# Rotated queries and keys transposed in two row tiles of 64 tokens from the eighth chunk on

### What is the reference?

```python
for t in range(S):
    ar, ai = (a_re_n[:, :, t, :, None], a_im_n[:, :, t, :, None])
    new_re = ar * S_re - ai * S_im
    new_im = ar * S_im + ai * S_re
    kv = np.einsum('bhd,bhe->bhde', k[:, :, t], v[:, :, t])
    S_re, S_im = (new_re + kv, new_im)
    y[:, :, t] = np.einsum('bhd,bhde->bhe', q[:, :, t], S_re)
...
h = x @ w_in                                  # first MLP
g = np.maximum(0.01 * h, h)
x = (g @ w_out).astype(np.float32)
h = x @ w_in                                  # second MLP, its own weights
g = np.where(h > 0.0, h, alpha * (np.exp(np.minimum(h, 0.0)) - 1.0))
return (g @ w_out).astype(np.float32)
```

### What was edited?

For chunks m = 7 to 23 each 128-token transpose of a head becomes two, of tokens 0 to 63 and 64 to 127. The first writes 64 columns of `even`, the second 64 columns of `odd`, so that a bank now holds one half of the tokens of all eight heads. All 16 transposes are issued together and counted once; the copies to `qd` and `kd` write 64 tokens of eight heads instead of 128 tokens of four, and both wait for all transposes. The transposes of the keys and the scores now wait for both copies ahead of them.

```diff
+    def tiled(m):
+        return m >= LEAD - 1
...
-                    act.wait_ge(cols_made, 4 * m + 2 * i + half + 1)
+                    act.wait_ge(cols_made, 4 * m + 2 * i + (2 if tiled(m) else half + 1))
...
-                    sc.copy(dst[:, 4 * half:4 * half + 4].rearrange("d h t -> d (h t)"), bank[0:D2, :]).then_inc(done, 1)
+                    if tiled(m):
+                        sc.copy(dst[:, :, half * HT:(half + 1) * HT], split(bank[0:D2, :], H)).then_inc(done, 1)
+                    else:
+                        sc.copy(dst[:, 4 * half:4 * half + 4].rearrange("d h t -> d (h t)"), bank[0:D2, :]).then_inc(done, 1)
...
-                        if used(m) and half == 1:
+                        if used(m) and (half == 1 or tiled(m)):
                             pe.wait_ge(masked, 2 * used(m))
                             if m > 2:
                                 pe.wait_ge(sum_ready, sums_before(m))
                     else:
-                        pe.wait_ge(q_out, 2 * m + half + 1)
-                    for h in range(4):
-                        ins = tr(bank[0:D2, h * P:(h + 1) * P],
-                                 rot[:, i, 4 * half + h].rearrange("p r d -> p (r d)"), ident[:])
-                    ins.then_inc(cols_made, 1)
+                        pe.wait_ge(q_out, 2 * m + (2 if tiled(m) else half + 1))
+                    if not tiled(m):
+                        for h in range(4):
+                            ins = tr(bank[0:D2, h * P:(h + 1) * P],
+                                     rot[:, i, 4 * half + h].rearrange("p r d -> p (r d)"), ident[:])
+                        ins.then_inc(cols_made, 1)
+                    elif half == 0:
+                        for h in range(H):
+                            cols = rot[:, i, h].rearrange("p r d -> p (r d)")
+                            for r, bank in enumerate(halves(m)):
+                                rows = slice(r * HT, (r + 1) * HT)
+                                ins = tr(bank[0:D2, h * HT:(h + 1) * HT], cols[rows], ident[rows, rows])
+                        ins.then_inc(cols_made, 2)
...
-                    pe.wait_ge(k_out, 2 * m + half + 1)
+                    pe.wait_ge(k_out, 2 * m + (2 if tiled(m) else half + 1))
```

More of the change, by code:

```diff
@@ L29, in fused @@
     E, D2, HP = H * D, 2 * D, H // 2
-    DA, DP = 32, 64
+    DA, DP, HT = 32, 64, P // 2
     DB = D - DA
```

### What does the profiler show before the change?

The page is one execution under the profiler, slowest core; times in us unless marked ns, Lnnn a source line. Parts: engine busy times, 40 slices in busy tenths (PEclk is TensorE's granted clock), DMA queues, the critical chain, the costliest instruction groups (busy, mean ns, idle before and its releaser), DMA issues.

```text
span 1040.1 us, 19276 instructions
## 1 busy us (share of the span) xinstructions
PE 999.0 (96%) x7566; PEld 896.6 (86%) x7566; DVE 674.2 (65%) x1361; ACT 575.9 (55%) x1089; POOL 3.5 (0%) x22
## 2 busy tenths in 40 slices
PE   1789999999999999999999999999999999999998
PEld 1678999988888888888888999999999999999997
DVE  7998988887778777777744476545444444444443
ACT  8987877777777777667652365333333233332322
POOL 1000000000000000000000000000000000000000
PEclk8899999999999999999999999999999999999999
DMA  7554332422222232223100244001010010010000
GB/s 151 103 125 103 70 55 46 79 39 39 62 39 40 39 70 41 45 40 84 39 1 1 91 129 138 1 1 62 1 61 1 1 61 1 23 39 1 31 1 34
DMA packets 163762, 51.65 MB, mean 50 GB/s; under 512 B 139217, under 2 KB 159825, under 8 KB 163665
## 3 DMA queue, kind: packets, MB, share of 16 engines
q1 hardware_dynamic: 163664, 50.35, 21.6%
HBM read 40.89 MB, written 9.44 MB: 48 GB/s over the span
## 4 chain that ended last, share of the span: by engine, by line
PE 90%; DVE 7%; issue 1%; ACT 1%; DMA 0%; SPq 0%; DVEq 0%; ACTq 0%
PE ph L867 37%; PE acc L887 33%; PE even L887 5%; PE even L949 2%; PE odd L949 2%; PE even L957 2%; PE odd L957 2%; PE even L979 1%; PE odd L1006 1%; PE chain L899 1%; PE even L988 1%; PE even L983 1%; PE even L992 1%; DVE qk L681 1%; PE chain L919 1%
## 5 line engine op out<-in xcount | busy, mean ns | idle before, releaser
L373 ACT CAST g_hi<-gf 128x512 fp32r<-128x512 f32 (+2 forms) x208 | 122.4, 588 | 217.1 <-PE even L887 128.9
L867 PE MATMUL ph<-x_hi,w_lo 128*128 128x512 f32 (+2 forms) x624 | 235.3, 377 | 0.0
L867 PE MATMUL ph<-x_lo,w_hi 128*128 128x512 f32 (+2 forms) x624 | 234.9, 376 | 0.0
L867 PE MATMUL ph<-x_hi,w_hi 128*128 128x512 f32 (+2 forms) x624 | 233.9, 375 | 0.0
L365 ACT ACTIVATE gx<-ph 128x512 f32<-128x512 f32 (+2 forms) x208 | 117.7, 566 | 158.2 <-PE ph L867 157.7
L570 DVE TENSOR_TENSOR g_lo<-gf,g_hi 128x512 fp32r<-128x512 f32 (+2 forms) x208 | 134.6, 647 | 106.6 <-ACT g_hi L373 106.1
L867 PEld LDWEIGHTS ph<-x_hi,w_lo 128*128 128x128 f32 x624 | 118.0, 189 | 19.0
L867 PEld LDWEIGHTS ph<-x_lo,w_hi 128*128 128x128 f32 x624 | 118.1, 189 | 16.7
L867 PEld LDWEIGHTS ph<-x_hi,w_hi 128*128 128x128 f32 x624 | 118.2, 189 | 16.2
L887 PE MATMUL acc<-g_hi,w_hi 128*128 128x512 f32 (+2 forms) x336 | 129.1, 384 | 0.4 <-DVE g_lo L570 0.2
L887 PE MATMUL acc<-g_hi,w_lo 128*128 128x512 f32 (+2 forms) x336 | 121.4, 361 | 0.0
(11 more groups left out here) (217 smaller groups left out, 1509.5 us busy)
## 6 DMA issues: line engine op xcount, KB each, us to landing
wraw<-in_moe_w_out SPq DMA_DIRECT2D x32, 192.0 KB
gate<-in_a_re SPq DMA_DIRECT2D x24, 192.0 KB, 4.1
gate<-in_a_im SPq DMA_DIRECT2D x24, 192.0 KB, 4.1
qk<-in_q SPq DMA_DIRECT2D x24, 192.0 KB, 3.1
qk<-in_k SPq DMA_DIRECT2D x24, 192.0 KB, 3.7
rot<-hidden SPq DMA_DIRECT2D x6, 768.0 KB, 5.9
out<-res SPq DMA_DIRECT2D x5, 768.0 KB, 4.3
wraw<-in_moe_w_in SPq DMA_DIRECT2D x48, 64.0 KB
```

What stands on the lines that cost most here:

```text
L373: sc.copy(gs[0][:, n % 2, 0:size], gf[:, n % 2, 0:size]).then_inc(g_hi, 1)
L867: ins = mm(ph[n % 2][:, 0:size], ws[hi][:, j, 0, kc * P:(kc + 1) * P], xs[lo][:, T % 2, kc, 0:size], start=i == 0, stop=i == KC * len(PART ...
```

### What were the times without the change?

| | before |
|---|---|
| time, median of 3 | 1040.92 us (1040.51 to 1042.99) |
| profiled execution | 1041.8 us, span 1040.1 us |
| TensorE busy | 999.0 us, 96% |
| VectorE busy | 674.2 us, 65% |
| ScalarE busy | 575.9 us, 55% |
| chain that ended last | 90% TensorE, 7% VectorE |

### What happened to the run time?

Run time stayed within half a per cent, down by 0.28%.

| | before | after |
|---|---|---|
| time, median of 10 runs each | 1040.72 us (1038.67 to 1043.30) | 1037.99 us (1036.87 to 1040.12) |
| ratio, 95% interval | 1 | 0.9972 (0.9962 to 0.9983) |
| span of the profiled execution | 1040.1 us | 1037.3 us |

The account below looks back on a forecast made before the run. TensorE alone was taken to set the time from 170 to 560 us. Per block 0.88 - 0.44 - 0.2 = 0.24 us, 8 us over 34 blocks, less 2 us for waits, leaves 6 us: 1035 us, range 1026 to 1046.

Parts of the forecast that it names:

- no switch cost at all: Entering and leaving the tiled stretches in the 34 transpose blocks costs nothing: gain 15 us, 1026 us.
- the strongest rival: Loads of the two row tiles don't overlap: a block takes 1.0 us, 4 us more in all, 1045 us; slower had 0.23.
- TensorE sets the time there: From 170 to 560 us TensorE is busy 388.35 of 390 us, so time saved shortens the kernel nearly one for one.
- the two tiles run side by side, a pair in 0.055 us: In each transpose block, a head's two row tiles stream 64 columns each together, so the block takes 0.44 us, not 0.88.
- weight loads of the two tiles might not overlap, 1045 us: In each block, 16 pairs of load and transpose at 0.05 us take 0.8 us, with switches 1.0 us; slower had 0.23.
- 0.2 us charged for the two switches of a block: Entering and leaving the tiled stretch was charged 0.2 us for each of 34 blocks, leaving 0.24 us saved a block.
- The 2 us taken off for waits: Waits that show up when TensorE comes earlier were expected to take 2 us of the 8 us saved.
- TensorE's own saving: Over the 34 transpose blocks, 0.24 us saved a block, 8 us in all, before waits.

### Why was the prediction right on the direction, and short on the price of the switches?

The measured time, 1037.99 us against 1040.72 us (ratio 0.9972, 0.9962 to 0.9983), lies inside the forecast range of 1026 to 1046 us and on the forecast side. The gain is a little under half of what I forecast: 2.7 us for 6. The range was 20 us wide, from no switch cost at all to the strongest rival, so that lying in it says little. By the forecast's own classes a gain of 0.28% is "within 0.3%", which had a chance of 0.15, and not clearly "faster", which had 0.62; the interval, 0.17 to 0.38%, lies across that edge.

**Main cause of the outcome.** A block of eight whole transposes took 0.88 us. In two row tiles (halves of TensorE's 128 rows, 64 tokens each) that work side by side, its streaming takes 8 x 0.055 = 0.44 us. TensorE pays for this with one way into the tiled form, 0.13 us, and one way out of it, 0.21 us. What is left is 0.44 - 0.34 = 0.10 us by these terms, 0.09 us by the chain of waits, 0.083 us by the whole stretch of the change (it took 386.02 us and takes 383.21 us, with 34 blocks). 34 blocks give 2.8 us. That the switches cost most of this, and not the long matmuls beside a block, was tested by itself. One way out and in again put into the middle of each block, with an extra whole transpose, made the kernel 1053.41 us; the same extra transpose ahead of the block made it 1041.66 us. By the stretch that is 0.26 us a block for one more way out and in.

**That TensorE sets the time there: right.** It is busy 388.39 of 390 us after the change and waits 1.6 us in that window, as before. The saved time arrived in full.

**That the two tiles run side by side, a pair in 0.055 us: right.** The chain shows 0.055 us a pair, behind the first of the eight pairs. When the same 16 transposes were ordered so that neighbours shared a tile, the kernel took 1047.45 us, and a block 0.85 us for 0.58. This agrees with the Trainium skill, "TensorEngine Tiling (Array Packing)", section Key Properties, which says that different tiles can load weights and multiply in parallel.

**That weight loads of the two tiles might not overlap, 1045 us: did not happen.** Loads and transposes of a pair start within 0.01 us of each other. The weight loads (PEld) of the kernel after, on the timeline:

```profile
319.57 0.48 PEld L916 LDWEIGHTS chain<-ident,ang 128*128 128x128 f32 x3
320.21 0.12 PEld L964 LDWEIGHTS even<-ident,rot 64*96 64x96 f32 x1 [0.17 <-issue]
320.22 0.12 PEld L964 LDWEIGHTS odd<-ident,rot 64*96 64x96 f32 x1
...
320.59 0.12 PEld L964 LDWEIGHTS even<-ident,rot 64*96 64x96 f32 x1
320.60 0.12 PEld L964 LDWEIGHTS odd<-ident,rot 64*96 64x96 f32 x1
320.80 0.19 PEld L893 LDWEIGHTS acc<-g_hi,w_hi 128*128 128x128 f32 x1
```

**The step that failed: 0.2 us charged for the two switches of a block.** They cost 0.34 us. I had two prices in front of me: the first group behind a switch into column tiles took 0.13 us more than the next, and the first whole transposes behind the tiles took 0.13 us more than such transposes take. These make 0.26 us, and I rounded them down to 0.2. The rest of the error is that a way out costs more ahead of the MLP's matmuls, 0.21 us (nine of them took 2.29 us instead of 2.08), than ahead of one whole transpose, where it measured 0.14 us. With 0.34 the sum is 0.88 - 0.44 - 0.34 = 0.10 us a block, 3.4 us, 1037.5 us.

The rows above show what a switch looks like. Within one form, loads run ahead of the matmuls: before the change, the load of the first whole transpose started 0.11 us ahead of its transpose and without a gap behind the loads ahead of it. Now the loads stand still for 0.17 us ahead of the first pair, and the first load of the MLP starts at 320.80 us together with its matmul, 0.15 us behind the last pair, where pairs come every 0.055 us. The Trainium skill, "TensorEngine Tiling (Array Packing)", section Key Properties, says that changing the tiling mode drains TensorE. These rows are in line with that; since the ends of matmuls are modelled, they do not show that TensorE was empty.

A short last matmul may be part of the price of the way out; how much is open. With whole transposes and a 64-column matmul on the whole array behind them, the nine MLP matmuls took 2.11 us, not 2.29. But behind two 8-column matmuls on the whole array, in the kernel before, they took 2.19 us, 0.11 more than 2.08. So at least 0.10 us of the 0.21 came only where the tiles changed. What divides 0.21 us ahead of the MLP from 0.14 us ahead of a whole transpose was not tried further: ahead of the MLP the loads are 128 instead of 96 columns wide and the matmuls 512 instead of 128 columns long.

**The 2 us taken off for waits: wrong.** TensorE's waits did not change, and whole transposes with all the new waits took 1040.78 us, ratio 0.9996 (0.9984 to 1.0008). The two errors had opposite effects on the forecast: the switches were 0.14 us a block too cheap, 4.8 us in all, and 2 us of waits were charged that never came. That they partly cancelled is luck: TensorE's own saving was put at 8 us, and 2.8 us came.

### What carries over to other kernels?

Row tiles saved half of the streaming of these transposes, but a stretch of them has a fixed price, here 0.27 to 0.34 us for the way in and out. Eight transposes of 128 columns (0.88 us) leave 0.09 us; by an estimate with 0.34 us six (0.66 us, of which 0.33 can be saved) would leave nothing. So lengthen the tiled stretches or lay them beside each other before adding more of them; no run here tried that. And alternate the row tiles from one instruction to the next, which is worth 0.26 us a block here.

### What did the runs show that was not expected?

- TensorE can take transposes of a second row tile ahead of earlier ones of the first: with eight of one tile ahead of eight of the other, the ninth in program order started 0.05 to 0.16 us ahead of the last three of the first tile. This is why the bad order cost 0.26 us a block and not 0.44.
- The way out of the tiled form is dearer ahead of wide matmuls (0.21 us) than ahead of one whole transpose (0.14 us), while the way in cost 0.13 us in both places where it was seen: behind 128-wide stationary operands and behind a 96-wide one.
